# GpSimd splits three weight panels during chunk 0's first product instead of after it

### Which function is being tuned?

```python
x = attention(q, k, v)                     # softmax over 128 keys with a slope per head; [4, 576, 512]
h = maximum(x @ w_in, 0)                   # 512 -> 1024
g = sigmoid(conv3(h, conv_w)) * h          # 3 taps, centred, per channel
x = g @ w_out                              # 1024 -> 512
gate = sigmoid(conv5(x, conv2_w))          # 5 taps, causal, per channel
y = (gate * (x @ w_val)) @ w_out2          # 512 -> 512 -> 512
```

### What was edited?

Before, GpSimd split panels 8 and 9 at beats 16 and 17 of chunk 0, and panels 10 and 11 at beats 10 and 14 of chunk 1. Now it splits panel 8 at beat 3, panel 9 at beat 5 and panel 10 at beat 7 of chunk 0, in each case behind the `g1_low` of that beat, and panel 11 at beat 14 of chunk 1 as before. No instruction is added or removed.

```diff
+SPLITS = ((0, 3), (0, 5), (0, 7), (1, 14))
@@ GpSimd's beat
                 if c == 0 and DOWN0 <= j < DOWN0 + PANEL // PIECE:
                     w_in_low(j - DOWN0)
-                if c == 0 and j in (DOWN0 + P_OUT, DOWN0 + P_OUT + 1):
-                    split_panel(P_VAL + j - DOWN0 - P_OUT)
-                if c == 1 and j in (KW + 2, KW + 6):
-                    split_panel(P_OUT2 + (j - KW) // 4)
+                if (c, j) in SPLITS:
+                    split_panel(P_VAL + SPLITS.index((c, j)))
```

### What did one profiled run look like?

The page is one execution under the profiler, slowest core; times in us unless marked ns, Lnnn a source line. Parts: engine busy times, 40 slices in busy tenths (PEclk is TensorE's granted clock), DMA queues, the critical chain, the costliest instruction groups (busy, mean ns, idle before and its releaser), DMA issues.

```text
span 438.6 us, 10153 instructions
## 1 busy us (share of the span) xinstructions
PE 416.8 (95%) x3632; PEld 381.0 (87%) x3632; DVE 318.8 (73%) x1118; ACT 278.0 (63%) x906; POOL 89.2 (20%) x125
## 2 busy tenths in 40 slices
PE   3879999977999999999999999999999999999997
PEld 2456779966889988998889988998889998999997
DVE  6775897788994878379894878468895777557760
ACT  4697785585767854496776855387766854276132
POOL 2011339966000500032000410023000220014000
PEclk9999999998999999999999999999999999999999
DMA  7829220000223002210223002120211000000002
GB/s 262 289 77 323 71 76 2 1 1 1 74 64 102 0 1 75 81 46 1 75 49 113 2 3 73 43 87 1 74 49 55 16 0 1 29 28 0 2 15 94
DMA packets 24274, 25.84 MB, mean 59 GB/s; under 512 B 6048, under 2 KB 18336, under 8 KB 24224
## 3 DMA queue, kind: packets, MB, share of 16 engines
q1 hardware_dynamic: 24224, 25.20, 17.9%
HBM read 20.47 MB, written 4.72 MB: 57 GB/s over the span
## 4 chain that ended last, share of the span: by engine, by line
PE 74%; ACT 9%; DVE 9%; POOL 4%; issue 2%; DMA 1%; SPq 0%; DVEq 0%; ACTq 0%
PE bank L959 18%; PE bank L960 18%; PE bank L961 18%; PE bank L933 7%; PE bank L902 6%; PE bank L892 6%; POOL w_lo L438 2%; ACT conv L550 2%; PE bank L1007 2%; DVE conv L752 2%; ACT bank L541 2%; DVE probs L667 1%; ACT conv L556 1%; POOL w_lo L420 1%; DVE probs L699 1%
## 5 line engine op out<-in xcount | busy, mean ns | idle before, releaser
L959 PE MATMUL bank<-g_hi,w_hi 128*128 128x288 f32 x384 | 116.6, 304 | 0.0
L960 PE MATMUL bank<-g_lo,w_hi 128*128 128x288 f32 x384 | 113.8, 296 | 0.0
L961 PE MATMUL bank<-g_hi,w_lo 128*128 128x288 f32 x384 | 113.6, 296 | 0.0
L444 POOL TENSOR_TENSOR g_lo<-conv,g_hi 128x288 fp32r<-128x288 f32 x64 | 52.9, 828 | 283.4 <-ACT g_hi L563 283.4
L752 DVE SCALAR_TENSOR_TENSOR conv<-bank,taps,conv 128x288 f32<-128x288 f32 (+1 forms) x128 | 65.6, 514 | 57.4 <-ACT conv L550 57.1
L959 PE MATMUL bank<-x_hi,w_hi 128*128 128x290 f32 (+1 forms) x352 | 104.0, 295 | 2.9 <-DVE conv L760 2.9
L960 PE MATMUL bank<-x_lo,w_hi 128*128 128x290 f32 (+1 forms) x352 | 104.0, 296 | 0.0
L961 PE MATMUL bank<-x_hi,w_lo 128*128 128x290 f32 (+1 forms) x352 | 103.8, 295 | 0.0
L959 PEld LDWEIGHTS bank<-g_hi,w_hi 128*128 128x128 f32 x384 | 72.9, 190 | 0.2 <-POOL g_lo L444 0.2
L960 PEld LDWEIGHTS bank<-g_lo,w_hi 128*128 128x128 f32 x384 | 72.8, 190 | 0.0
L961 PEld LDWEIGHTS bank<-g_hi,w_lo 128*128 128x128 f32 x384 | 72.7, 189 | 0.0
(11 more groups left out here) (53 smaller groups left out, 549.6 us busy)
## 6 DMA issues: line engine op xcount, KB each, us to landing
w_raw<-panels SPq DMA_DIRECT2D x12, 512.0 KB, 6.4
y_t<-y_sb SPq DMA_DIRECT2D x32, 144.0 KB, 1.7
q_tile<-q_t SPq DMA_DIRECT2D x16, 256.0 KB, 3.0
k_all<-k_t SPq DMA_DIRECT2D x16, 256.0 KB, 3.7
v_tile<-v_tiles SPq DMA_DIRECT2D x16, 256.0 KB, 2.7
q_tile<-q_t SPq DMA_DIRECT2D x4, 128.0 KB, 2.9
k_all<-k_t SPq DMA_DIRECT2D x4, 128.0 KB, 2.9
v_tile<-v_tiles SPq DMA_DIRECT2D x4, 128.0 KB, 2.8
```

The lines of the kernel that those rows point to most:

```text
L444: pool.tensor_tensor(g1_lo[:, m, :], conv[n % DEPTH][:, :], g1_hi[:, m, :], ALU.subtract).then_inc(g1_lo_done, 1)
L959: pe.matmul(out, w_hi[:, p, col:col + P], hi(k), start=start, stop=False)
L960: pe.matmul(out, w_hi[:, p, col:col + P], lo(k), start=False, stop=False)
L961: last = pe.matmul(out, w_lo[:, p, col:col + P], hi(k), start=False, stop=stop)
```

### How long did it take before?

| | |
|---|---|
| median of 3 runs | 439.12 us (438.77 to 440.92) |
| profiled execution | 440.43 us, span 438.6 us |
| TensorE (PE) busy | 416.8 us, 95% of the span |
| VectorE (DVE) busy | 318.8 us, 73% |
| ScalarE (ACT) busy | 278.0 us, 63% |
| GpSimd (POOL) busy | 89.2 us, 20% |

### Faster or slower?

Slower: a run takes 1.0% more time than it did.

The changed kernel is slower. In the first comparison it took 443.91 us (443.14 to 447.88, 4 runs) against 439.85 us (438.77 to 440.92, 4 runs) for the kernel before, a ratio of 1.0101 with a 95% interval of [1.0051, 1.0151]. Timed again beside the last experiment it took 443.52 us against 439.61 us, ratio 1.0067 [1.0028, 1.0106]. The profiled execution took 443.52 us, its span is 441.7 us. All ratios are of fast runs alone and are not the quotients of the medians beside them, which are over all runs: beside the first four experiments 4 of 31 runs of the kernel before (444.65 to 445.13 us) count as slow, and so does one of 444.78 us of the kernel with panel 11 early.

The account below looks back on a forecast made before the run. TensorE was taken to bound the kernel, losing time behind GpSimd between 62 and 106 us. The terms 4.9 - 2.9 - 3.6 = -1.6 us gave 437.5 us, range 434.8 to 441.2 us.

Parts of the forecast that it names:

- 4.9 us lost: Chunk 0: about 3.2 us of TensorE behind panel 10's split plus 1 to 2 us from slowed VectorE, delaying later products.
- 2.9 won ahead of the value product: Chunk 1: TensorE's 2.9 us wait before the value product, put down to two GpSimd splits, is hidden by the later start.
- 3.6 won behind it: Behind the value product: some 3.6 of 4.1 us of idle time and low clock won, as VectorE catches up.
- The wait in `down`: Chunk 0's down product: low parts end near 70 us behind a 4.0 us split, costing TensorE about 3.2 us.
- One to two microseconds more: VectorE, full from 52 to 64 us, meets panels 8 and 9's splits; slowed scalings and subtractions add 1 to 2 us.
- scalings to run twice as long beside a split: Between 62 and 106 us: VectorE's scaling runs twice as long beside GpSimd's splits as without.
- The low clock behind the new wait: Near 67 us: the new stall lowers TensorE's clock too, costing some 2 us; counted only on the slower side.
- the unlucky case: Strongest slower way: 3.2 stall, 3 VectorE, 2 clock, less 2.9 and 1 won: +4.3 us, 443.4 us.

Follow-up runs that it names:

- the last experiment: Changed kernel with only panel 8 split early (beat 3), panels 9 and 10 at beats 16 and 17 of chunk 0: 438.87 us against 439.61 us, ratio 0.9983.
- the first four experiments: Changed kernel with panel 10 back in chunk 1 (441.5 us), panel 10 at beat 9 (440.55), only panel 8 early at beat 7 (442.46), panel 11 early too (441.19).

### Why was the prediction wrong?

It forecast 437.5 us, a little faster, as 4.9 us lost, 2.9 won ahead of the value product and 3.6 won behind it. The kernel took 443.9 us. The main cause: GpSimd makes the low parts of chunk 0's last two blocks four microseconds later, because the split of panel 10 stands ahead of them in its queue. TensorE waits 3.65 us for the first, runs at half clock for 5.3 us behind that wait, and starts chunk 1's first product 6.2 us later; of this only 2.9 us is hidden and nothing is won later. With that one split moved two beats back, behind those low parts, the wait was 1.70 us, the time 440.55 us and the ratio to the kernel before 1.0026 [0.999, 1.0061]; the changed kernel, timed again, had 1.0067 [1.0028, 1.0106]. These intervals overlap, so it is the wait in the traces that shows the cause, and the times only agree with it. With only the split of panel 8 left early the wait was gone and the kernel took 438.87 us, ratio 0.9983 [0.9952, 1.0015], the time of the kernel before.

1. The wait in `down`, forecast as 3.2 us from the split of 4.0 us between two low parts: right in mechanism and nearly in size, 3.65 us. The split itself took 4.9 us in its new place, two of its four subtractions 1.2 us instead of 0.73, while VectorE was at subtractions of its own. With this split alone moved early it took 4.5 us and the wait was 3.50 us.
2. One to two microseconds more, from VectorE slowed by the splits of panels 8 and 9: the slowing is real but the term was not to be added. With these two splits alone (and none ahead of block 6) the wait was 1.70 us; together with panel 10's it was 3.65, only 0.15 more than with panel 10's alone, since VectorE's lateness passes under the split. The slowing itself, timeline of VectorE, changed kernel:

```profile
59.25 0.69 DVE L679 TENSOR_SCALAR guarded<-total 128x2 f32<-128x2 f32 x1
59.98 0.17 DVE L687 RECIPROCAL inverse<-guarded 128x2 f32<-128x2 f32 x1
60.18 1.19 DVE L699 TENSOR_SCALAR probs<-probs,inverse 128x64 f32<-128x64 f32 x2
...
61.99 0.77 DVE L679 TENSOR_SCALAR guarded<-total 128x2 f32<-128x2 f32 x1
62.80 0.17 DVE L687 RECIPROCAL inverse<-guarded 128x2 f32<-128x2 f32 x1
63.00 1.43 DVE L699 TENSOR_SCALAR probs<-probs,inverse 128x64 f32<-128x64 f32 x2
```

   In the kernel before, with GpSimd idle, the two additions (L679) took 0.16 us each and the two pairs of scalings (L699) 0.45 us each:

```profile
59.53 0.16 DVE L679 TENSOR_SCALAR guarded<-total 128x2 f32<-128x2 f32 x1
...
59.92 0.45 DVE L699 TENSOR_SCALAR probs<-probs,inverse 128x64 f32<-128x64 f32 x2
```

   The addition on 2 elements does not run slower, it waits for one GpSimd instruction to end. The first ends at 59.94 us; the piece of the split that GpSimd had begun at 58.62 ends at 59.91. The second ends at 62.77 us; GpSimd's low part, begun at 61.94 behind the split, ends at 62.74. The Trainium skill, SBUF — State Buffer, "Who interferes with whom", says of a VectorE instruction in a two-port mode, which `tensor_scalar` can enter, that whoever issues first gets the port pair that the two engines share for the whole instruction, and that the other fully blocks. This trace agrees for the two additions. The prediction took the scalings to run twice as long beside a split; for that it compared a pair of 128x64 and 128x128 elements beside a split (1.20 us) with a pair of 128x192 alone (0.55 us); the like pair alone takes 0.45 us, so the slowing was underrated.
3. The low clock behind the new wait was named only as part of the unlucky case, at 2 us. It is there in every trace with a wait of 1.7 us or more in `down`. In the changed kernel 21 matmuls started 0.24 us apart instead of 0.13, which is some 2.4 us. This is a term that the sum put at nothing. With the wait of 3.65 it makes up nearly all of the 6.2 us by which chunk 1's first product starts late.
4. The wait of 2.9 us ahead of the value product, to be hidden by the later start: right, it vanished. But most of it was not GpSimd's. ScalarE waited only 0.8 us for a low part there. Before, TensorE was simply ahead: it began chunk 1's first product at 74.8 us while ScalarE reached its first block at 80.9, behind the last gate of chunk 0. After, these are 80.7 and 84.8 us, so the lead shrank by 2.0 us, from 6.1 to 4.1. These 2.0 and the 0.8 us make up the 2.9, within 0.1.
5. The 3.6 us to be won behind the value product are the step that failed most: none came. The wait there is 2.32 us before and after, and the low clock follows it in both profiles. The reasoning was that TensorE starts later and VectorE catches up; but what VectorE and ScalarE do there hangs on chunk 0's `down` as well, and moved by the same 3.1 us (the wait ends at 102.6 us before, 105.8 after). The chain of work that ended last, followed back from this wait in the changed kernel, runs through VectorE's and ScalarE's work of chunk 1, ScalarE's start on it at 84.8 us and chunk 0's last gate to the wait in `down`. Nor was VectorE relieved ahead of the wait: panel 11's split sits at beat 14 in the program, but nothing holds it to that beat, so it ran at 100.1 us directly behind the last low part, beside the same scalings that panel 10's had slowed (1.07 and 1.19 us, before 1.08 and 1.20). Changed kernel:

```profile
100.12 1.17 POOL L417 CAST w_hi<-w_raw 128x512 fp32r<-128x512 f32 x2
...
102.36 1.19 DVE L699 TENSOR_SCALAR probs<-probs,inverse 128x64 f32<-128x64 f32 x2
```

   What did get faster is one pair of scalings behind the wait, 0.55 us where the kernel before took 1.38 beside panel 11's split, and it won nothing: from the end of the wait to the end of the span both take 336.0 us. With panel 11 split early as well, the second pair took 0.45 us, the wait fell to 1.09 us, the clock stayed up, and the kernel took 441.19 us. Between two traces whose clock falls in the same places this is 1.4 us less than the changed kernel. So a gain exists, but not in this change, and even with it the ratio to the kernel before was 1.0026 [0.9992, 1.006], no gain over that kernel.

The sum with the measured sizes: 3.65 + 2.4 - 2.9 - 0 = +3.2 us, against +3.35 between the two profiles. The forecast of -1.6 us thus missed by 3.6 us never won, 2.4 us of low clock left out and 0.45 us on the wait, less the 1.7 us for VectorE that did not add. The prediction also named an unlucky case of 443.4 us: a low clock behind the new stall for 2 us, 3 us from VectorE, and only 1 us won later. It came close to the measured 443.9 us partly by luck: the low clock was there, but the 3 us were not, and neither was the 1 us won. The 95% interval of the first comparison is +2.2 to +6.6 us, that of the second +1.2 to +4.7.

What stays open: why the clock falls behind the 2.32 us wait in some executions and not in others of the same kernel. It decides much of the time: the changed kernel took 443.97 us in the median of eight runs with a mean clock of 0.988, and 439.83 and 440.10 us in two with 0.996. Of the 3.7 us between the two profiled ones 2.2 lie behind the start of `down`, the other 1.5 are the start. That the waits make the fall likelier is seen; that they alone decide it is not. The late fall is priced: from the end of the wait of 2.32 us to the end of the span the traces take 336.0 us where the clock falls and 334.5 us where it stays up. Of 50 runs of the kernel before in the two later comparisons none was at 0.988. The spread of the start, some microseconds, also moves the medians, and the times of single kernels are not resolved below about 1 us.

### What carries over to other kernels?

Work that is moved to an earlier place on an in-order engine has to be checked against what stands next in that queue, and above all against who waits for it: one split of 4 to 5 us made TensorE wait 3.5 us when it stood ahead of two low parts and added no wait behind them. A place in the program is not a time: work without a wait runs as soon as the queue gets to it, so moving one of two splits away only let the other slide into its place. And before a later wait is booked as a gain, ask whether its releaser hangs on the same stretch that the change delays; if so the wait moves along, whole.

### What did the runs show of the hardware?

- A VectorE instruction on 2 elements took 0.69 and 0.77 us beside a piece of a split and a low part on GpSimd, and 0.16 us without; scalings of 0.45 us a pair took 1.07 to 1.43 us. The other way round, pieces of a split of 0.73 us took 1.17 to 1.29 us beside VectorE's subtractions. The custom reductions of the scores, which read PSUM, and the convolution taps kept their 0.21 to 0.35 and 0.51 us beside the same splits.
- TensorE's clock fell to its lower level behind waits of 1.70, 3.50 and 3.65 to 3.67 us in `down`, for 3 to 5.5 us of its work each. Behind the late wait of 2.32 or 2.33 us it fell in four traces (the kernel before, the changed one, the one with a single split at beat 7, the one with panel 8 alone early) and stayed up in three (panel 10 back in chunk 1, panel 10 behind block 7, the changed kernel again).
- The start varies: chunk 0's `down` began between 59.8 and 66.0 us in these traces, before any of the waits that the change made. Differences of 1 us are read only from that point on.
